# Routing shares worked out once behind the block lists, GpSimd splits held for the last routing turn, last weights split in two halves

### What does this kernel compute?

```python
# attention: q, k, v are (4, 8, 576, 64); keys and values are means over groups of 8
k_p = k.reshape(B, H, Sp, 8, D).mean(axis=3)
v_p = v.reshape(B, H, Sp, 8, D).mean(axis=3)
attn = softmax(scale * q @ k_p.T)                      # with + 1e-9 under the sum
x = (attn @ v_p) as (2304 tokens, 512)

# mixture: 8 experts, w1 (8, 512, 1024), w2 (8, 1024, 512)
noisy_logits = x @ w_gate + log1p(exp(x @ w_noise)) * noise
top2 = np.argpartition(-noisy_logits, 2, axis=1)[:, :2]
top2_w = exp(top2_l - top2_l.max(-1)); top2_w /= top2_w.sum(-1) + 1e-9
for e in range(8):
    for k in range(2):
        mask = top2[:, k] == e
        out[mask] += top2_w[mask, k, None] * (np.maximum(x[mask] @ w1[e], 0.0) @ w2[e])

# network: w_in (512, 2048), w_out (2048, 512)
h = out @ w_in
return np.maximum(0.01 * h, h) @ w_out
```

### Which lines change?

- `weigh` is no longer called once for each routing turn. It runs once for all tiles, at the end of the list work; the exponentials of the gaps are kept for all tiles in a tile of their own, `gap_exp`. ScalarE computes those of the last turn after it has issued the load of the first block's rows, and not before.
- GpSimd sends four rows-of-tile of the third turn, then waits for the last turn's `place` before it goes on with pairs of one chunk split and two sends.
- The list for the gather is made in two parts: `list_y_rows` after block 1's `split_h`, `finish_y_rows` (with `weigh`) after block 2's. `place_late` and the transposes of `turn_late` move behind by one block.
- The first eight chunks of the last stage are split as soon as all `up` products are done; the other eight after the last block, with the gathers of tiles 2 to 5 before chunks 8, 10, 12 and 14 instead of after chunks 1, 4, 7 and 10.
- On TensorE `add_late(0)` and the addition of tile 0 move from the last `down` to ahead of it.

```diff
--- before.py
+++ after.py
@@ -147,7 +147,8 @@
         picks = sb("picks", [P, 2, TURN_MAX, EXPERTS])
         ranked_picks = sb("ranked_picks", [P, 2, TURN_MAX, EXPERTS])
         gates_sb = sb("gates_sb", [P, TURN_MAX, 2 * EXPERTS])
-        top = sb("top", [P, 6, TURN_MAX])
+        top = sb("top", [P, 3, TURN_MAX])
+        gap_exp = sb("gap_exp", [P, TILES])
         picks_sum = sb("picks_sum", [P, EXPERTS])
         slots_f = sb("slots_f", [P, TILES, 2])
         code = sb("code", [P, TILES, 2])
@@ -503,18 +504,22 @@
             for n in range(SPLIT_FIRST):
                 split_chunk(n)
             n = SPLIT_FIRST
-            for turn in range(len(TURNS)):
+            for turn in range(EARLY_TURNS):
                 rows = rows_of(turn)
                 for at in range(0, len(rows), 2):
                     send_rows(turn, rows[at:at + 2])
                     if n < CHUNKS:
                         split_chunk(n)
                         n += 1
-                    elif turn >= EARLY_TURNS:
-                        if n == CHUNKS:
-                            pool.wait_ge(x_sent_early, 16 * EARLY_SENT)
-                        split_next(1, n - CHUNKS, second_chunk(n - CHUNKS), 2 * STAGE)
-                        n += 1
+            rows = rows_of(EARLY_TURNS)
+            send_rows(EARLY_TURNS, rows[0:4])
+            pool.wait_ge(slots_ready, len(TURNS))
+            pool.wait_ge(x_sent_early, 16 * EARLY_SENT)
+            for turn, rows in ((EARLY_TURNS, rows[4:]), (EARLY_TURNS + 1, rows_of(EARLY_TURNS + 1))):
+                for at in range(0, len(rows), 2):
+                    split_next(1, n - CHUNKS, second_chunk(n - CHUNKS), 2 * STAGE)
+                    n += 1
+                    send_rows(turn, rows[at:at + 2])
 
             def await_last_use(s):
 
@@ -551,15 +556,17 @@
             pool.wait_ge(y_listed, 1)
             for t in range(OUTS[0]):
                 gather(t, LATE_ROW)
+            pool.wait_ge(h_summed, 2 * BLOCKS)
+            for c in range(W2 // CHUNK):
+                split_next(EXPERTS + 1, c, c, 2 * STAGE)
+            pool.wait_ge(blocks_done, BLOCKS)
+            pool.wait_ge(y_out, 16 * BLOCKS)
             done = OUTS[0]
-            pool.wait_ge(blocks_done, BLOCKS)
-            for c in range(CHUNKS):
-                split_next(EXPERTS + 1, c, c, 2 * STAGE)
-                if c + 1 in MIX_AT:
-                    if done == OUTS[0]:
-                        pool.wait_ge(y_out, 16 * BLOCKS)
+            for c in range(W2 // CHUNK, CHUNKS):
+                if c % 2 == 0:
                     gather(done, (BLOCKS + 1) * P)
                     done += 1
+                split_next(EXPERTS + 1, c, c, 2 * STAGE)
             for t in range(done, TILES):
                 gather(t, (BLOCKS + 1) * P)
 
@@ -725,13 +732,8 @@
                 for k in range(KF):
                     if first and k == KF // 2:
                         turn_rows(b + 1)
-                    if last and k == KF // 2:
-                        pe.wait_ge(y_copied, FIRST_LATE + 1)
-                        pe.wait_ge(late_copied, 1)
-                        add_late(0)
                     if last and k == KF - 2:
-                        for tile in range(OUTS[0]):
-                            add_mixed(tile)
+                        add_mixed(1)
                     if k % 4 == 0:
                         pe.wait_ge(hT_split, b * 2 + k // 4 + 1)
                     hi, lo = (bass.ds(base + (part * STAGE + W2 + k * D), D) for part in range(2))
@@ -762,6 +764,10 @@
                 turn_rows(b + 1)
                 down(b - 1, expert_of(b - 1), False)
                 turn_h(b)
+            pe.wait_ge(y_copied, FIRST_LATE + 1)
+            pe.wait_ge(late_copied, 1)
+            add_late(0)
+            add_mixed(0)
             down(BLOCKS - 1, EXPERTS - 1, False, True)
             add_late(1)
 
@@ -878,7 +884,7 @@
 
                 n = TURNS[r]
                 act.wait_ge(gap_ready, r + 1)
-                act.activation(top[:, 3, 0:n], top[:, 2, 0:n], ACT.Exp).then_inc(gap_exped, 1)
+                act.activation(gap_exp[:, TURN_FROM[r]:TURN_FROM[r] + n], top[:, 2, 0:n], ACT.Exp).then_inc(gap_exped, 1)
 
             act.preload_act_table_set("natural_log_exp_and_others")
             act.wait_ge(k_zeroed, 1)
@@ -901,7 +907,6 @@
                     copy_v(VMAP_AT.index(step), 1)
             exp_gap(len(TURNS) - 2)
             log_scale(len(TURNS) - 1)
-            exp_gap(len(TURNS) - 1)
 
 
             def load_rows(b):
@@ -938,6 +943,7 @@
 
             act.wait_ge(first_known, 2)
             load_early(0, early_landed)
+            exp_gap(len(TURNS) - 1)
             copy_rows(0)
             relu(0)
             copy_h(0)
@@ -1104,6 +1110,8 @@
                 link(dve.scalar_tensor_tensor(out=logit[:, 0:n, :], in0=picks[:, 0, 0:n, :], scalar=-BIG,
                                               in1=logit[:, 0:n, :], op0=ALU.mult, op1=ALU.add))
                 link(dve.tensor_reduce(top[:, 1, 0:n], logit[:, 0:n, :], axis=AX.X, op=ALU.max))
+                if r >= 1:
+                    dve.wait_ge(gap_exped, r)
                 dve.tensor_tensor(top[:, 2, 0:n], top[:, 1, 0:n], top[:, 0, 0:n], ALU.subtract).then_inc(gap_ready, 1)
                 link(dve.tensor_tensor(tmp[:, 0:n, :], logit[:, 0:n, :], by_expert(top[:, 1, 0:n]), ALU.is_equal))
                 link(dve.tensor_tensor(tmp[:, 0:n, :], tmp[:, 0:n, :], rev[:, 0:n, :], ALU.mult))
@@ -1128,14 +1136,14 @@
                 dve.tensor_tensor(row_of[:, :], row_of[:, :], totals, ALU.add).then_inc(slots_ready, 1)
                 dve.wait_ge(slots_ready, r + 1)
 
-            def weigh(r):
-                n = TURNS[r]
-
-                dve.wait_ge(gap_exped, r + 1)
-                link(dve.tensor_scalar(top[:, 4, 0:n], top[:, 3, 0:n], 1.0, 1e-9, ALU.add, ALU.add))
-                link(dve.reciprocal(top[:, 5, 0:n], top[:, 4, 0:n]))
-                link(dve.tensor_copy(of_turn(mix, r, 0), top[:, 5, 0:n]))
-                link(dve.tensor_tensor(of_turn(mix, r, 1), top[:, 5, 0:n], top[:, 3, 0:n], ALU.mult))
+            def weigh():
+
+                total, share = (x[:, :, :].rearrange("p t e -> p (t e)")[:, 0:TILES] for x in (z_abs, z_exp))
+                dve.wait_ge(gap_exped, len(TURNS))
+                link(dve.tensor_scalar(total, gap_exp[:, :], 1.0, 1e-9, ALU.add, ALU.add))
+                link(dve.reciprocal(share, total))
+                link(dve.tensor_copy(mix[:, :, 0], share))
+                link(dve.tensor_tensor(mix[:, :, 1], share, gap_exp[:, :], ALU.mult))
 
             def need_rows(b):
 
@@ -1154,7 +1162,6 @@
                     if PLACE_AT.index(step) == EARLY_TURNS - 1:
                         need_rows(0)
                         need_rows(1)
-                    weigh(PLACE_AT.index(step))
                 for u in K_AT.get(step, ()):
                     pool_k(u)
                 for u in V_AT.get(step, ()):
@@ -1172,7 +1179,6 @@
                     pick_second(SECOND_AT.index(step))
             place(len(TURNS) - 2)
             need_rows(2)
-            weigh(len(TURNS) - 2)
             pick_first(len(TURNS) - 1)
             pick_second(len(TURNS) - 1)
             place(len(TURNS) - 1)
@@ -1253,6 +1259,15 @@
                 then(dve.tensor_tensor(to_y, by_expert(slots_f[:, :, :]), of_picks(first_moved), ALU.is_ge))
                 then(dve.tensor_tensor(to_y, to_y, of_picks(moved), ALU.mult))
                 then(dve.tensor_tensor(to_y, to_y, of_picks(val), ALU.subtract))
+
+            def finish_y_rows():
+
+                def of_picks(x):
+                    return x.unsqueeze(1).unsqueeze(1).to_broadcast([P, TILES, 2, EXPERTS])
+
+                def by_expert(x):
+                    return x.unsqueeze(3).to_broadcast([P, TILES, 2, EXPERTS])
+
                 then(dve.tensor_tensor(is_pick, of_picks(rev[:, 0, :]), by_expert(code[:, :, :]), ALU.is_equal))
                 then(dve.tensor_tensor(to_y, to_y, is_pick, ALU.mult))
                 then(dve.tensor_reduce(code[:, :, :], to_y, axis=AX.X, op=ALU.add))
@@ -1263,7 +1278,7 @@
                                               op0=ALU.is_lt, op1=ALU.mult))
                 then(dve.tensor_copy(y_rows[:, 0:OUTS[0], :], code[:, 0:OUTS[0], :]))
                 dve.tensor_copy(y_rows[:, OUTS[0]:TILES, :], slots_f[:, OUTS[0]:TILES, :]).then_inc(y_listed, 1)
-                weigh(len(TURNS) - 1)
+                weigh()
 
             def place_late():
 
@@ -1289,8 +1304,12 @@
             split_rows(3)
             copy_y(1, False)
             split_h(2)
+            finish_y_rows()
+            split_rows(4)
+            copy_y(2, False)
+            split_h(3)
             place_late()
-            with dve.Fori(3, BLOCKS - 1) as b:
+            with dve.Fori(4, BLOCKS - 1) as b:
                 split_rows(b + 1)
                 copy_y(b - 1, False)
                 split_h(b)
@@ -1361,7 +1380,7 @@
```

(2 more changed lines are left out.)

### What does the profiler show before the change?

One profiled execution on the slowest core, in us unless ns is written; L12 is line 12 of the kernel. 1 busy time (PEld: TensorE's weight loads), 2 busy tenths in 40 slices (PEclk: granted clock), 3 DMA queues, 4 the chain that ended last, 5 costly groups with the idle time before them and its releaser, 6 DMA issues.

```text
span 1087.7 us, 16353 instructions
## 1 busy us (share of the span) xinstructions
PE 1039.9 (96%) x5208; PEld 874.5 (80%) x5209; DVE 389.3 (36%) x691; ACT 272.9 (25%) x498; POOL 379.7 (35%) x414
## 2 busy tenths in 40 slices
PE   5988589999999999999999998999999999999998
PEld 4878577888888888888888887788888888888887
DVE  5988745222121221222221222653333333332222
ACT  3533022222222222222222221232222222222222
POOL 3338781371908255371908203951000100000000
PEclk9989599999999999999999999999999999999999
DMA  8945452251514334251514212521001101001001
GB/s 298 334 150 187 171 192 78 87 155 50 172 60 150 92 112 125 82 159 48 174 58 147 94 48 79 150 73 59 20 20 58 39 20 58 20 1 39 1 1 39
DMA packets 53926, 106.05 MB, mean 98 GB/s; under 512 B 7424, under 2 KB 7552, under 8 KB 53888
## 3 DMA queue, kind: packets, MB, share of 16 engines
q1 hardware_dynamic: 35456, 63.59, 18.8%
q10 hardware_dynamic: 12672, 23.07, 6.4%
q0 software_dynamic: 5760, 18.88, 5.2%
HBM read 77.47 MB, written 28.05 MB: 97 GB/s over the span
## 4 chain that ended last, share of the span: by engine, by line
PE 86%; DVE 8%; issue 2%; DMA 1%; POOL 1%; ACT 1%; ACTq 0%; SPq 0%; DVEq 0%; POOLq 0%
PE ps L658 25%; PE ps L660 25%; PE ps L659 25%; PE ps L684 3%; PE ps L665 2%; PE ps L616 2%; PE ps L594 1%; DVE maxima L1034 1%; PE ps L604 1%; PE ps L773 1%; POOL w_split L501 1%; DVE k_sum L1020 1%; DMA k_raw<-in_kT_dram 1%; DVE x_rows L1052 0%; DMA y_in<-y_blocks,y_rows 0%
## 5 line engine op out<-in xcount | busy, mean ns | idle before, releaser
L501 POOL TENSOR_TENSOR w_split<-w_raw,w_split 128x512 fp32r<-128x512 f32 x144 | 186.3, 1294 | 12.0
L499 POOL TENSOR_SCALAR w_split<-w_raw 128x512 fp32r<-128x512 f32 x144 | 91.7, 637 | 237.5 <-PE ps L660 235.8
L658 PE MATMUL ps<-w_split,hT_hi 128*128 (+1 forms) x344 | 140.0, 407 | 4.1 <-DVE hT_lo L1192 4.1
L658 PE MATMUL ps<-w_split,xs_hi 128*128 (+1 forms) x344 | 138.9, 404 | 3.8 <-DVE xs_lo L1185 3.0
L660 PE MATMUL ps<-w_split,hT_lo 128*128 (+1 forms) x344 | 135.8, 395 | 0.0
L659 PE MATMUL ps<-w_split,hT_hi 128*128 (+1 forms) x344 | 135.5, 394 | 0.0
L659 PE MATMUL ps<-w_split,xs_hi 128*128 (+1 forms) x344 | 135.3, 393 | 0.0
L660 PE MATMUL ps<-w_split,xs_lo 128*128 (+1 forms) x344 | 135.1, 393 | 0.0
L543 POOL DMA_INDIRECT y_in<-y_blocks,y_rows x36 | 34.8, 965 | 244.4 <-DVE x L1307 191.7
L658 PE MATMUL ps<-x_hi,w_split 128*128 128x512 f32 (+1 forms) x320 | 119.4, 373 | 0.6 <-DVE x_lo L1340 0.6
L1352 DVE TENSOR_TENSOR g_sb<-h_small,ps 128x512 f32<-128x512 f32 (+1 forms) x80 | 50.7, 634 | 191.2 <-ACT h_small L1002 191.1
(11 more groups left out here) (165 smaller groups left out, 1525.6 us busy)
## 6 DMA issues: line engine op xcount, KB each, us to landing
w_raw<-in_wall_dram SPq DMA_DIRECT2D x160, 256.0 KB
xs<-x_sorted ACTq DMA_DIRECT2D x45, 256.0 KB, 2.8
y_blocks<-y_sb ACTq DMA_DIRECT2D x43, 256.0 KB, 2.0
k_raw<-in_kT_dram SPq DMA_DIRECT2D x16, 288.0 KB, 5.5
q_sb<-in_qT_dram SPq DMA_DIRECT2D x18, 256.0 KB, 5.1
v_raw<-in_vT_dram SPq DMA_DIRECT2D x16, 288.0 KB, 5.0
out_dram<-h_sb SPq DMA_DIRECT2D x10, 256.0 KB, 2.0
x_sorted<-zero_rows SPq DMA_DIRECT2D x9, 256.0 KB, 3.9
```

Source lines behind the costliest of these rows:

```text
L499: pool.tensor_scalar(hi, w_raw[:, a, :], 1.0, 0.0, ALU.mult, ALU.add).then_inc(split_hi, 1)
L501: pool.tensor_tensor(lo, w_raw[:, a, :], hi.bitcast(F32), ALU.subtract).then_inc(split, 1)
L658: pe.matmul(out_ap, lhs_hi, rhs_hi, start=first, stop=False)
```

### How long did it take before?

| | before |
|---|---|
| median of 3 executions | 1091.28 us |
| lowest, highest | 1083.99, 1092.06 us |
| the profiled execution | 1089.44 us |
| its span in the profile | 1087.7 us |
| mean granted TensorE clock | 0.978 |
| TensorE (PE) busy | 1039.9 us, 96% |
| VectorE (DVE) busy | 389.3 us, 36% |
| GpSimd (POOL) busy | 379.7 us, 35% |
| ScalarE (ACT) busy | 272.9 us, 25% |
| chain that ended last | PE 86%, DVE 8%, issue 2%, DMA 1%, POOL 1%, ACT 1% |

### What happened to the run time?

| | before | after |
|---|---|---|
| median | 1088.93 us (4 runs) | 1075.90 us (4 runs) |
| lowest, highest | 1083.99, 1092.06 us | 1074.86, 1076.59 us |
| the profiled execution, its span | 1089.44, 1087.7 us | 1074.86, 1072.8 us |
| TensorE busy | 1039.9 us | 1035.0 us |
| mean granted clock | 0.978 | 0.981 |

The gain is 11 to 15 us.

What follows compares the result with a forecast made beforehand. The prediction took TensorE to bound the kernel, idling outside attention only at a few joints. Its terms, 3.6 + 1.5 + 2.0 + 2.0 + 1.0 = 10.1 us, led from 1091.28 to 1081.2 us, range 1076 to 1089.

Steps and rivals of the forecast that it cites:

- `weigh` out of the last chain: Last routing turn: four links of `weigh`, about 0.2 us each, leave VectorE's serial chain; 0.8 us.
- GpSimd's weight splits held back until the last turn's placing: Last routing turn: without GpSimd's splits alongside, the stretched VectorE links ahead of the ranking give back about 1.3 us.
- Block 0's load ahead of the last exponential: Start of block 0: its rows landed 1.5 us too late; with the load issued earlier they are there in time.
- The list work moves along without gain: Behind block 0's start: the list work still meets the splits and moves along; no gain.
- Block 3's rows between the two parts of the list: Block 3: one wait for `xs_lo`, from the long list work, goes when that work is cut in two; 1.5 us.
- The late products fill the wait of the last down: End of the experts: `add_late(0)` and a tile's addition fill the last `down`'s wait for `hT_lo`; 2.0 us.
- Tiles 2 to 5 in the network: Gathers still arrive before their steps, VectorE is disturbed less; about 2 of the 2.5 us for `x` go.
- Attention: two calls of `weigh` fewer on a VectorE that is nearly full there: Attention: two earlier calls of `weigh` leave a nearly full VectorE, gaining 1 us of their 1.6.
- The feared way to slower: GpSimd becomes the limit, last scatter and tile 2's gather late: 1096 us; chance 0.06 for slower by over 1%.

### Why was the prediction right, and where it was not?

The gain is 13.0 us by the medians of the first set (1088.93 to 1075.90 us) and 14.6 by those of the second (1089.03 to 1074.47). Main cause, as far as the traces place it: the change takes TensorE's waits away at joints where it stood still behind short serial work of the other engines, above all around the last turn of the routing. Between the starts of the third ranking and of block 0's first matmul the kernel before took 15.1 and 16.6 us in its two traces, the changed one 11.2 and 12.4: 4.0 us, the largest piece outside attention. Late products moved ahead of the last down give 2.0 us, the last weights split in two halves 0.9 us (with these two changes alone the kernel before took 1083.79 us against 1086.61, 2.8 us less), the list cut in two 0.9 to 1.8 us (from block 1 to the last turn of h 512.2 and 511.3 us before, 510.4 in both traces after). That makes 8.2 us. The other 5 to 6 us lie in attention (113.5 and 115.3 us to the third ranking before, 111.0 and 111.7 after) and in the scatter between executions, and what makes them is not shown. The work of TensorE did not change: 5208 matmuls in both.

The prediction added 10.1 us of such joints to come from 1091.28, the median of three runs, to 1081.2 us. The measured ratio, 0.9898, puts that base at 1080.1 us. The changed kernel's own median, 1075.9 us, lies at the lower end of the forecast's range, 1076 to 1089, because a fourth run brought the median before down to 1088.93. The number fits better than its terms do: what could be placed is less than was forecast without attention (8.2 against 9.1 us), and the rest came out several times larger than the 1.0 us forecast for it. That the two nearly met is luck in part. Step by step:

- **`weigh` out of the last chain, 0.8 us.** Right. With the shares put back into each routing turn the four links took 0.81 us there. That kernel was 3.2 us slower in all, a figure uncertain by the 2.4 us by which the chips differ.
- **GpSimd's weight splits held back until the last turn's placing, 1.3 us.** Right in this pair of kernels. Both traces of the kernel before show the same stretched links (0.55 or 0.56, 0.42 or 0.40, and 0.89 us ahead of the ranking, 1.07 or 1.08 behind it, where their like takes 0.2), and the time between the two last rankings fell from 9.1 us to 6.9 and 7.1, where this step and the one above forecast 2.1 less. With the shares put back and the splits still held it is 7.7 us, so holding the splits is worth 1.4. The Trainium skill, SBUF — State Buffer, section "SBUF: two separate sides", tells of one port pair that VectorE and GpSimd share as an exclusive lock, which an operation of VectorE with two inputs in SBUF can meet when GpSimd reads SBUF. The traces agree in that the stretched links ahead of the ranking all have two inputs in SBUF and each ended within 0.05 us of the start or end of one of the two operations of a GpSimd split. What the step left out is that the price hangs on timing: with the splits let loose again in the changed kernel, one trace showed one stretched link, 0.3 us, since GpSimd was still sending rows. Its four runs were 2.2 us slower on average, with the same uncertainty, and most of that is not placed.
- **Block 0's load ahead of the last exponential, 1.5 us.** Right in direction: the load left at 122.2 us before and at 115.0 after, and the wait for it, 1.5 and 3.1 us in the two traces of before, is gone in the first after; in the second after, 1.0 us of waiting is left. From the last ranking to block 0 it took 6.0 and 7.5 us before, 4.3 and 5.3 after. This step alone was not tried.
- **The list work moves along without gain.** Right: block 0 still waits for it, 2.7 us after and 2.1 before, and the time from block 0 to block 1 is 20.3 and 19.0 us against 19.7 and 19.8.
- **Block 3's rows between the two parts of the list, 1.5 us.** Right in kind, the size taken from one trace. TensorE's wait at block 3 was 1.5 us in one trace of the kernel before and 0.7 in the other, and is gone in both after; the stretch from block 1 to the last turn of h is shorter by 1.8 and 0.9 us.
- **The late products fill the wait of the last down, 2.0 us.** Right. Put back alone, they brought exactly the 2.00 us wait again. The pair of first traces seemed to show 3.6 us, and this was a trap: 1.6 us of it was a half clock behind that wait in the one trace of the kernel before, which its second trace and the run with the products put back did not have.
- **Tiles 2 to 5 in the network, 2.0 us.** Too large, and for another reason than was said. The 2.5 us of waits for `x` were taken as the kernel's and were one execution's; the second trace of the kernel before has 0.2 us. With the last weights whole again the stretch took 0.9 us more, not in waits for `x` (0.2 us) but in TensorE's busy time, 35.3 against 34.4 us. What makes it is open.
- **Attention: two calls of `weigh` fewer on a VectorE that is nearly full there, 1.0 us.** Not settled. The first pair of traces has 2.5 us there, the second 3.6. Of these, 0.9 and 0.8 us are a shorter wait for the first keys (9.8 us before, 8.9 and 9.0 after), which no edit touches, and 1.4 and 2.8 us are less busy time of TensorE for the same 682 matmuls, which is no wait for VectorE. The six traces without those calls have the third ranking at 111.0 to 117.4 us, the four with them at 112.9 to 120.8: the medians, 112.2 and 114.4, differ by 2.2 us, and the ranges overlap.

So one term was a microsecond too large, and most others fit within a microsecond each; that of attention stands against 5 to 6 us that nothing here assigns. The chances leaned to "within 1%", 0.57 against 0.37 for faster by more; the ratio of the first set lies just past that line, 1.02% faster, and that of the second further, 1.4%. The feared way to slower, with GpSimd's sends and gathers late, did not come: the last rows left at 144.1 us, at 146.5 before, and the gathers of tiles 2 to 5 were in time (0.4 us of waits for `x` after).

What stays open: how much of the 2 to 4 us in attention is from the two calls of `weigh` and how much is scatter, since kernels with the same attention differ by 6 us there; why TensorE is busy for longer in the network with the last weights whole; and what the held splits are worth in the time as a whole, as the changed kernel was not run beside the one in which they were let loose.

### What carries over to other kernels?

Where one engine is 96% busy, look at its list of waits and not at its busy time alone: waits of 1 to 3 us behind serial chains of small operations were together worth 7 to 8 us here, at no cost in TensorE's work. Take small results that nobody needs yet out of such a chain, and order the next load ahead of them. Before a wait of one trace is booked as a gain, see a second execution: the stretched links of the last routing turn came back to a few hundredths of a microsecond, while the waits behind a gather, the load and block 3's rows, and the lower clock, did not. Run the kernel that others are compared with on the same chip: here one kernel's medians on two chips differed by 2.4 us, as much as the steps that were to be told apart.

### What did the runs show of the hardware?

- The granted clock behind the same idle of TensorE is not the same each time. Of three traces with a wait of 1.98 to 2.00 us at one place, one shows half clock behind it (0.50, 1.2 instead of 2.4 GHz, starts 0.43 us apart in place of 0.23, 1.6 us lost) and two full clock; one of those two is of the same kernel as the one with half clock. The Trainium skill, TensorE: Matmul & The Clock Gate, Part 1, "What's actually happening", says of a kernel's start that the same kernel shows different numbers of slow matmuls from run to run. These two traces of one kernel show the like in its middle, at 663 us.
- The scatter of whole runs lies mostly in attention. From the third ranking to the end, the two traces of the changed kernel and the two with only the splits let loose or the shares put back lie between 961.7 and 962.3 us, and the three with one of the end changes undone between 963.0 and 963.8. Up to the third ranking these seven range from 111.0 to 117.4 us, with a mean granted clock from 40 to 110 us of 0.90 to 0.83. A difference of a few microseconds is better read from the intervals behind attention than from few total times.
- GpSimd's sends of rows (DMA_INDIRECT, 0.96 us each) left VectorE's links at 0.18 us when another send followed; its splits stretched them to 0.4 to 1.1 us. The send just ahead of a split is the exception. In the ten traces, from 60 to 140 us, 35 links with two inputs in SBUF started in the last 0.65 us of such a send. 27 of them were stretched, and each ended 0.01 to 0.05 us after the split's recorded start. Of the 8 that were not, two started over 0.6 us ahead of the send's end and were done before it, and six of 0.31 us reached the split's start without being stretched. Of 224 such links beside sends that no split followed, none was stretched.
